# A low-half subtraction on GpSimd that waits for VectorE's decay total, and small VectorE operations moved with it

**Profile.** How to read it: one execution, slowest core, us unless ns; L and a number is a source line. 1 busy time by engine, 2 the same in 40 slices (tenths; PEclk the granted TensorE clock), 3 DMA queues, 4 the chain that set the end, 5 groups by cost and what they waited for, 6 DMA issues and landing times.

```text
span 1265.9 us, 21708 instructions
## 1 busy us (share of the span) xinstructions
PE 1211.7 (96%) x7971; PEld 1168.6 (92%) x7972; DVE 519.3 (41%) x899; ACT 404.6 (32%) x818; POOL 137.5 (11%) x133
## 2 busy tenths in 40 slices
PE   8989669999999799999999999999999999999998
PEld 7878558999899699999999999999999999999998
DVE  8999653443344333341242243134334224224312
ACT  5767324544445331231131132123223113113211
POOL 4566112222222100000000000000000000000000
PEclk9999879999999989999999999999999999999999
DMA  6886322443344250011011011011002001300001
GB/s 234 283 246 229 109 81 94 143 152 122 116 170 138 96 198 19 20 63 38 1 50 50 0 50 50 0 51 51 1 1 88 13 1 50 124 0 0 19 19 37
DMA packets 51358, 101.43 MB, mean 80 GB/s; under 512 B 7312, under 2 KB 32912, under 8 KB 51296
## 3 DMA queue, kind: packets, MB, share of 16 engines
q1 hardware_dynamic: 42688, 82.71, 19.5%
q0 software_dynamic: 3520, 10.82, 2.5%
q10 hardware_dynamic: 5088, 7.08, 1.6%
HBM read 85.85 MB, written 14.75 MB: 79 GB/s over the span
## 4 chain that ended last, share of the span: by engine, by line
PE 87%; DVE 8%; issue 3%; DMA 1%; ACT 0%; DVEq 0%; POOL 0%; ACTq 0%; SPq 0%; POOLq 0%
PE bank L775 11%; PE bank L776 11%; PE bank L777 11%; PE bank L790 11%; PE bank L792 11%; PE bank L791 11%; PE bank L684 3%; PE bank L686 3%; PE bank L685 3%; PE bank L696 3%; PE bank L698 3%; PE bank L697 3%; DVE suf L1072 2%; PE bank L707 2%; DVE scores L1093 1%
## 5 line engine op out<-in xcount | busy, mean ns | idle before, releaser
L1011 ACT ACTIVATE act_hi<-bank 128x384 fp32r<-128x384 f32 x256 | 126.0, 492 | 576.0 <-PE bank L777 576.0
L775 PE MATMUL bank<-xt_hi,w_hi 128*128 128x384 f32 x768 | 259.4, 338 | 3.2 <-DVE xt_lo L1465 3.2
L776 PE MATMUL bank<-xt_lo,w_hi 128*128 128x384 f32 x768 | 259.0, 337 | 0.0
L777 PE MATMUL bank<-xt_hi,w_lo 128*128 128x384 f32 x768 | 258.9, 337 | 0.0
L790 PE MATMUL bank<-w_hi,act_hi 128*128 128x384 f32 x768 | 258.7, 337 | 0.0
L792 PE MATMUL bank<-w_hi,act_lo 128*128 128x384 f32 x768 | 258.2, 336 | 0.0
L791 PE MATMUL bank<-w_lo,act_hi 128*128 128x384 f32 x768 | 258.1, 336 | 0.0
L1492 DVE SCALAR_TENSOR_TENSOR act_lo<-bank,act_hi 128x384 fp32r<-128x384 f32 x256 | 142.4, 556 | 175.0 <-ACT act_hi L1011 175.0
L775 PEld LDWEIGHTS bank<-xt_hi,w_hi 128*128 128x128 f32 x768 | 145.4, 189 | 3.8 <-issue 3.8
L776 PEld LDWEIGHTS bank<-xt_lo,w_hi 128*128 128x128 f32 x768 | 145.4, 189 | 0.0
L777 PEld LDWEIGHTS bank<-xt_hi,w_lo 128*128 128x128 f32 x768 | 145.3, 189 | 0.0
(11 more groups left out here) (189 smaller groups left out, 1350.8 us busy)
## 6 DMA issues: line engine op xcount, KB each, us to landing
inputs<-qka SPq DMA_DIRECT2D x24, 512.0 KB, 4.5
w_raw<-w1b SPq DMA_DIRECT2D x8, 1536.0 KB, 6.5
w_raw<-w2b SPq DMA_DIRECT2D x8, 1536.0 KB, 7.0
w_raw<-w1a SPq DMA_DIRECT2D x7, 1536.0 KB, 7.3
w_raw<-w2a SPq DMA_DIRECT2D x7, 1536.0 KB, 6.6
inputs<-gated SPq DMA_DIRECT2D x24, 256.5 KB, 2.9
vin<-v SPq DMA_DIRECT2D x24, 256.0 KB, 4.8
x_rows<-x_sb ACTq DMA_DIRECT2D x24, 192.0 KB, 3.1
```

What stands on the lines that cost most here:

```text
L775: pe.matmul(o[:, 0:BLK], w1_hi[:, k, w], xt_hi[:, k, cols], start=(k == 0), stop=False)
L776: pe.matmul(o[:, 0:BLK], w1_hi[:, k, w], xt_lo[:, k, cols], start=False, stop=False)
L777: last = pe.matmul(o[:, 0:BLK], w1_lo[:, k, w], xt_hi[:, k, cols], start=False, stop=(k == KT - 1))
L1011: act.activation(act_hi[:, f, :], d_h[f % BANKS][:, 0:BLK], ACT.Relu).then_inc(dh_hi, 1)
```

**Starting point.**

| what | value |
|---|---|
| time, median of 3 runs | 1267.75 us (1263.97 to 1268.72) |
| time of the profiled execution | 1267.65 us, span 1265.9 us |
| TensorE busy | 1211.7 us (96%) |
| VectorE busy | 519.3 us (41%) |
| ScalarE busy | 404.6 us (32%) |
| GpSimd busy | 137.5 us (11%) |
| mean granted TensorE clock | 0.981 of full speed |
| attention ends (last logits are summed) | about 150 us after the start |

**Task.**

```python
# q, k, v, alpha: (4, 8, 768, 48)
for t in range(S):
    state = alpha[:, :, t, :, None] * state + np.einsum('bhd,bhe->bhde', k[:, :, t], v[:, :, t])
    y[:, :, t] = np.einsum('bhd,bhde->bhe', q[:, :, t], state)
# x = y as (3072, 384); experts w1 (E, 384, 1024), w2 (E, 1024, 384)
en = expert_emb / (np.linalg.norm(expert_emb, axis=-1, keepdims=True) + 1e-06)
logits = xn @ en.T / tau              # xn: rows of x over their norms
expert_idx = np.argmax(logits, axis=1)
out[mask] = gate_w[mask, None] * (np.maximum(x[mask] @ w1[e], 0.0) @ w2[e])   # E = 8
# second layer, E = 4, all experts for all tokens
p = domain_probs / (domain_probs.sum(-1, keepdims=True) + 1e-09)
out += p[:, e:e + 1] * (np.maximum(x @ w1[e], 0.0) @ w2[e])
```

**Modification.** Before GpSimd subtracts a piece of the low half in its step n, it now waits until `total` of the decay of step n + 1 has been made, which has a semaphore of its own. The three parts of `embeddings` are done in the steps 6 to 8 within `decay`, right after `total`, and no longer at the end of steps 7 to 9. `shares` goes from step 20 to step 22.

```diff
@@ gpsimd, step
                 if FIRST_PART + LAG <= least < FIRST_PART + LAG + PARTS:
                     part = bass.ds((n - (FIRST_PART + LAG)) * PART, PART)
                     pool.wait_ge(part_hi, n - (FIRST_PART + LAG - 1))
+                    pool.wait_ge(total_made, n + 2)
                     pool.tensor_tensor(w_lo[:, part], w_raw[:, part], w_hi[:, part].bitcast(F32),
                                        ALU.subtract).then_inc(part_lo, 1)
@@ vector, decay
                 dve.tensor_tensor(total[:, :, :], gate0[:, bass.ds(m, 1), :].rearrange("p o a -> p a o"),
-                                  pairs(suf[j][:, :])[:, :, 0:1], ALU.mult).then_inc(dve_order, own.one())
+                                  pairs(suf[j][:, :])[:, :, 0:1], ALU.mult).then_inc(total_made, 1)
                 dve.wait_ge(dve_order, own.now())
+                dve.wait_ge(total_made, m + 1)
+                if least in (9, 10, 11):
+                    embeddings(least - 9)
                 dve.tensor_tensor_scan(cum[j][:, :], here, starts[:, :], 0.0,
                                        ALU.mult, ALU.add).then_inc(dve_order, own.one())
@@ vector, step
                 if least in (2, 4, 5):
                     constants(least)
-                if least in (7, 8, 9):
-                    embeddings(least - 7)
-                if least == STEPS - 4:
+                if least == STEPS - 2:
                     shares()
```

More of the change, by code:

```diff
@@ L211, in build @@
         decay_ready = sem("decay_ready")
+        total_made = sem("total_made")
         first_loaded = sem("first_loaded")
@@ L1118, in _ @@
             decay(2, 2, 0, 2)
-            ahead, each = own.n, 4
+            ahead, each = own.n, 3
             def step(n, b, c, least):
```

**Predicted.** VectorE was taken to pace the attention, with TensorE's 5.14 us a step the next limit. Savings of 8.9 us plus about 1 us, less some 0.5, gave about 9.5 us: 1258.3 us, range 1253 to 1264.

**After the run.** New time over old: 0.9938, so faster.

The changed kernel took 1258.43 us (median of 6 runs, 1257.40 to 1260.71), the kernel before, run beside it, 1266.54 us (6 runs, 1263.97 to 1268.72). The ratio is 0.9938, with a 95% interval of 0.9923 to 0.9953: faster by 0.6%, some 8 us. A second set of runs gave 0.9948 (0.9935 to 0.9961), some 6.6 us; its interval contains 0.995, so that the gain is over 0.5% is shown by the first set alone. The forecast was 1258.3 us, in a range of 1253 to 1264.

What follows compares the result with a forecast made beforehand.

Steps and rivals of the forecast that it cites:

- a small VectorE operation stands until GpSimd's ends: VectorE in attention: `total` takes 0.93 us beside a GpSimd piece, 0.15 without; nine steps pay these 0.78 us.
- the scan is not slowed and `dstate` waits 0.1 to 0.2 us: Piece starts after `total`, beside the 1.22 us `cum` scan; `dstate` behind it waits 0.1 to 0.2 us for its end.
- the forecast's 7 us saved on `total`: VectorE in attention: about 7 us saved on `total`, though not all VectorE savings were expected to count.
- The way to the other side: `dstate` and scan stand for whole pieces, 1.3 us in twelve steps: about 1275 us; slower by over 0.5% given 0.02.
- TensorE's own work of 5.14 us a step becomes the limit: Attention steps: TensorE needs 5.42 us from scores 13 to 14, idles only 0.28, so 5.14 us becomes the limit.
- Up to 3.7 us for `embeddings`: Scores of step 9 to 13: four steps take 24.27 us, against 20.6 at TensorE's limit; 3.7 us saved at most.
- 4.9 us were forecast: Scores 14 to 23: 49.8 us become 44.9, six steps at 5.14 and three lighter, VectorE-held ones at about 4.7.
- About 1 us from a TensorE that no longer idles before step 23: Step 23's scores took 1.70 instead of 1.16 us after 1.85 us idling; without it, they and later matmuls save about 1.
- 8.9 us between the scores of steps 9 and 23: Attention's main saving: 3.7 us for steps 9 to 13, 0.3 for 13 to 14, 4.9 for 14 to 23.
- 0.5 us taken back: Last part of `embeddings` meets the first piece once, for some 1.2 us; this takes back some 0.5 us.

**Why the prediction was right, and which of its terms were off.**

**The outcome and its cause.** The forecast of 1258.3 us was met (1258.43 us), and so was its direction. The main cause is that small VectorE operations no longer stand behind GpSimd's tensor operations on VectorE's chain. Moving two groups of them away, `embeddings` (the norms of the expert embeddings) and `shares` (the shares of the second layer), without the new wait, made the kernel 0.28% faster (ratio 0.9972, 0.9961 to 0.9982). From the score matmuls of step 9 to those of step 23 it took 3.7 us less (75.76 against 79.47 us). With the wait of GpSimd's pieces (its subtractions of a low half of the weights) as well, 5.3 us less (74.20 us). For `embeddings` the gain is that of the stalls: its seven operations stand on VectorE's chain as before, and took 6.1 us and now 2.0. For `shares` two things are not separated: it took 2.8 us on the chain, and now 1.1 us where VectorE has nothing else to do.

**That a small VectorE operation stands until GpSimd's ends: right.** `total`, the product that the wait is for, took 0.93 us with a piece beside it and ended 0.02 us after the piece, and took 0.17 us when the piece waited for it. An operation of `shares` fell from 1.25 to 0.18 us. The Trainium skill says so too, in "SBUF — State Buffer", section "SBUF: two separate sides": a GpSimd operation that reads SBUF and a VectorE operation with two inputs in SBUF need the same pair of ports, whoever starts first holds it for its whole instruction, and the other stands. The trace agrees for `total`, with these numbers.

**That the scan is not slowed and `dstate` waits 0.1 to 0.2 us: right in the mean.** The `cum` scan took 1.22 us beside a piece as without one. `dstate`, the state times its decay, which VectorE computes behind that scan, took 0.557 us in the mean instead of 0.400, and 0.91 us once. Over 14 steps these are 2.2 us, which the forecast's 7 us saved on `total` did not count. The way to the other side, 1.3 us of standing in each step, did not come.

**That TensorE's own work of 5.14 us a step becomes the limit where `total` stood: wrong.** This is the step that failed. Between the score matmuls of steps 13 and 21, where eight stalls of 0.78 us went, the changed kernel needs 43.34 us instead of 43.60: 0.3 us won, while 2.4 (eight steps from 5.45 to 5.14 us) were counted on. TensorE's idle time in front of its scores (0.28 us) was read as all the room there was. Another ring lay at nearly the same length: ScalarE copies x after TensorE's turn matmuls, squares it, checks the gates twice, casts a weight piece, and only then copies the next y, for which the next turn matmuls wait, 5.37 us in all. With the second gate check cut from 0.70 to 0.29 us the changed kernel took 40.37 us for those eight steps, 5.05 us each with TensorE busy for 40.16 us, while the same cut in the kernel before changed nothing (43.53 us, ratio 1.0005, 0.9994 to 1.0016). So VectorE's stalled chain was the limit before, and ScalarE's ring took over when it had fallen by 0.04 us a step. TensorE's own need is 5.05 us, a little under the 5.14 that were forecast; the trace of the kernel before has a step of that length already, from the scores of step 9 to those of step 10 (5.06 us).

**Up to 3.7 us for `embeddings`: right in kind, a little too large.** The stretch in which it stood fell by 2.9 us (24.27 to 21.37). Moving `embeddings` as well as `shares` gave 2.5 us more than moving `shares` alone. Its last part met a piece once, as foreseen, and stood for 0.7 us (0.91 us instead of 0.17), not for 1.2.

**`shares` and the last steps.** From the scores of step 21 to those of step 23 the kernel before took 11.60 us, the changed one 9.49. With `shares` moved alone it took 10.20, so 1.4 us come from the move and 0.7 from the wait, which takes away the ninth stall of `total` (1.03 us, in the step after the scores of step 21). For steps 14 to 23 as a whole 4.9 us were forecast, and the trace shows 2.4 (49.78 to 47.36 us). With the second gate check shortened as well, and so ScalarE's ring out of the way, it is 3.9 us (45.89 us). So 1.5 of the missing 2.5 us are the ring's. The last 1.0 is probably a third limit that the forecast did not have, which no run isolates: in the step after the scores of step 21 VectorE waited for the transfer of the gates, for 0.61 us in the changed kernel, for 1.70 us with the shorter check as well, and not at all before.

**About 1 us from a TensorE that no longer idles before step 23: the size came, the cause is not shown.** The profile has 1.54 us there (12.18 to 10.64 us from that front to the last logits), as TensorE's granted clock in the stretch was 0.86 before and 1.00 after. But the kernel before with the shorter check idled for the same 1.85 us ahead of that front, kept a clock of 1.00 and took 10.64 us. Over whole executions the changed kernel does have the higher clock, 0.9855 in the mean of 11 against 0.9835 in 46, and at the slope seen between executions (0.80 us per 0.001) this is worth 1.6 us. The kernel with both moves and without the wait had lost that idle time too (0.39 us), and its clock was 0.9838. So the idle time before step 23 does not account for it.

**How the sum came out right all the same: by luck.** Forecast were 8.9 us between the scores of steps 9 and 23, 1 us of clock and 0.5 us taken back, 9.5 us in all, counted down from 1267.75 us, the median of three runs. Measured were 5.3 us between those scores in the trace, 5.0 (give or take 0.7) in whole executions at the same clock, and 1.6 us of clock. The rest is the starting point: the 46 later executions of the kernel before have their middle at 1265.0 us, 2.7 us below the number that the forecast started from. The main term was some 3.6 us too large, and the starting point some 2.7 us too high, which hid most of that.

**That the three parts do not add up.** The wait alone gave a ratio of 1.0012 (0.9999 to 1.0025), and 0.5 us more between the scores of steps 9 and 23. In this trace one step ran in part at TensorE's lower clock level and took 1.0 us more than before; by an estimate from these numbers, the wait alone would stand at about 0.5 us less without that. What is left of the difference lies between steps 9 and 13: where `embeddings` still stood among GpSimd's products, VectorE lost what it had always lost there, while the first pieces, which had been harmless beside VectorE's masking of the scores, now held up `dstate` (0.90 us once). On top of the moves the same wait brought 1.6 us by the trace and 2.1 us by the whole times at the same clock.

**What to carry to other kernels.**

When one engine sets the pace and another idles for only 0.3 us a step, look for every ring of nearly the same length before counting what a shorter chain brings: follow what each engine does in program order between two hand-overs, here ScalarE's work between two copies of y, and not only the bottleneck and the next busiest engine. A small operation that stands until another engine's long one ends should be put where that engine has nothing to run, and the long one beside an operation that does not stand; such moves must be timed with each other, as the wait of the long one was worth nothing measurable alone and some 2 us on top of the other moves. To see which of two rings binds, take a little work from one of them in both kernels: if only one kernel moves, that is the answer. And before a forecast that comes out right is believed, its starting point has to be measured again beside the result, and the granted clocks of the executions compared: here these two held 2.7 and 1.6 us of a forecast gain of 9.5.

**What the runs showed of the hardware that was not expected.**

Not every VectorE operation stood. With a GpSimd tensor operation running, the reciprocal of 128x8 took 0.20 us (at 64.84 us, inside the piece of 64.69 to 65.96), and the scan with one operand in PSUM took 1.22 us, while the `tensor_scalar` on the same 128x8 right after the reciprocal took 0.91 us.

TensorE's granted clock was 0.86 from 137.5 to 149.7 us in one trace of the kernel before, against 1.00 in the same work of the kernel before with the shorter gate check and of the kernel with the wait alone, after idle times of 1.85, 1.85 and 1.92 us. In the kernel with the wait alone it fell elsewhere, in a step that had begun after 2.31 us of idling: it was at the lower level (0.50) from 78.4 to 81.5 us, and the step took 6.66 us instead of 5.67. The idle time just ahead of a stretch does not decide it.

Executions of one kernel differ in their mean granted clock by up to 0.007 (0.979 to 0.986 for the kernel before), and 0.001 of it goes with 0.80 us of the 1265, which is as much as many of the differences measured here.
